# First tile's loads in buffers of their own, weight parts cut a row ahead on ScalarE and VectorE, and two engines' programs written out without loops

## What was changed

Of the first tile, units 2 and 3 get buffers of their own in space that is free until the second tile (`q_first`, `k_first`, `v_first`), and every unit's loads of q, k and v have semaphores of their own. The issuing is shared out: q and v on SyncE, k of units 0 and 1 on ScalarE, k of units 2 and 3 on GpSimd. GpSimd only loads the parts of the first layer's weights now; ScalarE rounds them (`round_w1`) and VectorE subtracts (`cut_w1`), parts 0 to 3 during the first four units, part f+2 at row H of feature f of the first tile. GpSimd's preparation of the second layer's weights begins when the last part is cut. The numbers of `keep_warm` matmuls around the first scores go from 34 and 34 to 22 and 24. The loops over pairs of tiles of ScalarE and VectorE are written out, in both layers, and TensorE's first and last tile with threaded attention are taken out of its loop.

```diff
+        q_first, k_first, v_first = (place(f"{n}_first", [P, 2, COLS], F32, at_x1 + 2 * KB * i) for i, n in enumerate("qkv"))
+        def load_first(engine, n, keys):
+            dst, src = (k_of(n), k) if keys else (q_of(n), q)
+            for i in range(SLICES):
+                head, features = 2 * n + SQ * i // D, slice(SQ * i % D, SQ * i % D + SQ)
+                engine.dma_start(dst[SQ * i:SQ * i + SQ, :].rearrange("r (g d) -> r g d", d=SQ),
+                                 of_tile(src)[0, 0, head][:, features].rearrange("(g r) d -> r g d", r=SQ)
+                                 ).then_inc((k_loaded_first if keys else q_loaded_first)[n], 32)
 SyncE
-            load_qk(0, (0, 0), 0)
-            load_qk(1, (0, 0), 1)
-            load_v(0, (0, 0), 0)
-            serve(0, (0, 0), (0, 1))
+            load_first(sp, 0, False)
+            load_first(sp, 1, False)
+            load_v_first(0)
+            load_first(sp, 2, False)
+            load_v_first(1)
+            load_first(sp, 3, False)
+            load_v_first(2)
+            load_v_first(3)
+            load_qk(UNITS, (0, 1), 0)
+            load_qk(UNITS + 1, (0, 1), 1)
+            load_v(UNITS, (0, 1), 0)
 GpSimd
-            pool.wait_ge(qk_loaded[0], QK_UNIT)
+            pool.wait_ge(k_loaded_first[0], QK_UNIT // 2)
+            load_first(pool, 2, True)
+            load_first(pool, 3, True)
+            pool.wait_ge(q_loaded_first[1], QK_UNIT // 2)
             load_w1(0)
-            cut_w1(0)
-            pool.wait_ge(qk_loaded[0], 2 * QK_UNIT)
+            pool.wait_ge(q_loaded_first[2], QK_UNIT // 2)
             load_w1(1)
             load_w1(2)
-            for i in range(1, 2 * G1):
-                if i + 2 < 2 * G1:
-                    load_w1(i + 2)
-                cut_w1(i)
+            pool.wait_ge(q_loaded_first[3], QK_UNIT // 2)
+            load_w1(3)
+            for i in range(W1_FIRST, 2 * G1):
+                pool.wait_ge(w1_loaded[i - 2], 16)
+                load_w1(i)
+            pool.wait_ge(w1_lo, 2 * G1)
 TensorE
-            with pe.Fori(0, PAIRS) as j:
-                for p in range(2):
-                    tile1(2 * j + p, p, True)
+            tile1(0, 0, True)
+            with pe.Fori(0, PAIRS - 1) as j:
+                tile1(2 * j + 1, 1, True)
+                tile1(2 * j + 2, 0, True)
+            tile1(LAST - 1, 1, True)
 ScalarE
+            def round_w1(i):
+                act.wait_ge(w1_loaded[i], 16)
+                nc.scalar.activation(w1[i // 2][:, i % 2, 0, :], w1_raw[i // 2][:, i % 2, 1, :], ACT.Copy).then_inc(w1_hi, 1)
...
                 for place, (kind, f) in enumerate(ROW):
+                    if first and kind == "H" and f - LAG + W1_FIRST < 2 * G1:
+                        round_w1(f - LAG + W1_FIRST)
...
+            load_first(act, 0, True)
+            load_first(act, 1, True)
             exps(0, PROB_AHEAD[0])
             for n in range(UNITS):
                 evac_pt_ahead(n)
                 if n + 1 < UNITS:
                     exps(n + 1, PROB_AHEAD[(n + 1) % 2])
                 evac_x(n, 0, n, 0, True)
+                round_w1(n)
...
-            with act.Fori(0, PAIRS) as j:
-                for p in range(2):
-                    tile1(j, p, True)
+            tile1(0, 0, True, True)
+            for j in range(0, PAIRS - 1):
+                tile1(j, 1, True)
+                tile1(j + 1, 0, True)
+            tile1(PAIRS - 1, 1, True)
...
-            with act.Fori(0, PAIRS - 1) as p:
+            for p in range(0, PAIRS - 1):
 VectorE
+            def cut_w1(i):
+                dve.wait_ge(w1_hi, i + 1)
+                nc.vector.tensor_tensor(w1[i // 2][:, i % 2, 1, :], w1_raw[i // 2][:, i % 2, 1, :],
+                                        f32(w1[i // 2][:, i % 2, 0, :]), ALU.subtract).then_inc(w1_lo, 1)
...
                 if n + 1 < UNITS:
                     shift(n + 1, PROB_AHEAD[(n + 1) % 2])
+                if n > 0:
+                    cut_w1(n - 1)
             cut_x(UNITS - 1, 0, UNITS - 1, True)
+            cut_w1(UNITS - 1)
```

More of the change, by code:

```diff
@@ L72, in chunk_attention_two_ffn @@
     BUILD_AT = 2
+    W1_FIRST = UNITS
     ROW = [(kind, f + lag) for f in range(F1) for kind, lag in (("H", LAG), ("O", 0))]
@@ L118, in chunk_attention_two_ffn @@
         x = place("x", [P, 2, 2, DC, COLS], F32R, at)
+        at_x1 = at + 2 * DC * KB
         y_raw = [place(f"y_raw{p}", [P, DC, COLS], F32, at + 2 * DC * KB * p) for p in range(2)]
@@ L193, in chunk_attention_two_ffn @@
         v_loaded = [sem("v_loaded_even"), sem("v_loaded_odd")]
+        q_loaded_first, k_loaded_first, v_loaded_first = ([sem(f"{a}_loaded_first{c}") for c in range(UNITS)] for a in "qkv")
         qk_turned = sem("qk_turned")
@@ L232, in chunk_attention_two_ffn, with q_of, k_of, v_of @@
         QK_UNIT, V_UNIT = 32 * 2 * SLICES, 32 * 2
-        loads = lambda unit, n, c: unit // 2 * (n - c % 2) + unit
+        loads = lambda unit, n, c: unit // 2 * (n - UNITS - c % 2) + unit
         OUTS = 16 * 2 * SUBS
+        def q_of(n):
+            return (qn if n < 2 else q_first)[:, n % 2, :]
+        def k_of(n):
+            return (kn if n < 2 else k_first)[:, n % 2, :]
+        def v_of(n):
+            return (vn if n < 2 else v_first)[:, n % 2, :]
+        def load_first(engine, n, keys):
[5 more added lines that the diff above has]
+                                 ).then_inc((k_loaded_first if keys else q_loaded_first)[n], 32)
         def steps_under(end):
@@ L278, in load_qk @@
             def load_qk(n, place, c):
-                if not isinstance(n, int) or n >= 2:
-                    sp.wait_ge(qk_turned, 2 * (n - 1))
+                sp.wait_ge(qk_turned, 2 * (n - 1))
                 for dst, src in ((qn, q), (kn, k)):
@@ L295, in load_v @@
             def load_v(n, place, c):
-                if not isinstance(n, int) or n >= 2:
-                    sp.wait_ge(attn, n - 1)
+                sp.wait_ge(attn, n - 1)
                 for b, h2 in QUADRANTS:
@@ L314, in serve, with load_v_first @@
                             load(n + c + lead, after, c + lead - UNITS)
-            load_qk(0, (0, 0), 0)
-            load_qk(1, (0, 0), 1)
-            load_v(0, (0, 0), 0)
-            serve(0, (0, 0), (0, 1))
+            def load_v_first(n):
+                for b, h2 in QUADRANTS:
+                    sp.dma_start(v_of(n)[half(h2 ^ b), :].rearrange("r (g b d) -> r g b d", b=2, d=D)[:, :, b, :],
+                                 of_tile(v)[0, 0, 2 * n + h2].rearrange("(g b r) d -> b r g d", b=2, r=CHUNK)[b]
+                                 ).then_inc(v_loaded_first[n], 16)
+            load_first(sp, 0, False)
[9 more added lines that the diff above has]
+            load_v(UNITS, (0, 1), 0)
             with sp.Fori(0, PAIRS - 1) as j:
@@ L368, in load_w1 @@
                     pool.dma_start(w1_raw[g][:, 1, 1, :].rearrange("p (f n) -> p f n", f=2), w_out1_v[g]).then_inc(w1_loaded[i], 16)
[L370 to L379, removed]
             nc.gpsimd.memset(ident[:, :], 0.0).then_inc(ready, 1)
@@ L519, in turn_probs_ahead, with before_weigh @@
                 mm.then_inc(probs_turned, 1)
-            def before_weigh(n, c):
+            def before_weigh(n, c, ahead=False):
                 pe.wait_ge(pt_ready, n + 1)
-                pe.wait_ge(v_loaded[c % 2], loads(V_UNIT, n, c))
+                if ahead:
+                    pe.wait_ge(v_loaded_first[n], V_UNIT)
+                else:
+                    pe.wait_ge(v_loaded[c % 2], loads(V_UNIT, n, c))
                 if counted(n):
@@ L527, in weigh @@
             def weigh(n, c, ahead=False):
+                values = v_of(n) if ahead else vn[:, c % 2, :]
                 for g2 in range(GROUPS // 2):
                     for b, h2 in QUADRANTS:
-                        mm = nc.tensor.matmul(weighed(ahead)[half(h2), b, chunk(g2)], vn[half(h2 ^ b), c % 2, chunk(2 * g2 + b)],
+                        mm = nc.tensor.matmul(weighed(ahead)[half(h2), b, chunk(g2)], values[half(h2 ^ b), chunk(2 * g2 + b)],
                                               pt[half(h2 ^ b), chunk(GROUPS // 2 * b + g2)], start=True, stop=True)
@@ L600, in _ @@
             pe.wait_ge(ready, 2)
-            keep_warm(34)
+            keep_warm(22)
             before_score(0, True)
             score(0)
-            keep_warm(34)
+            keep_warm(24)
             def first_hidden(f, c):
@@ L625, in _ @@
                     keep_warm(8)
-                before_weigh(n, n)
+                before_weigh(n, n, True)
                 weigh(n, n, True)
@@ L756, in relu_square, with tile1 @@
                 nc.scalar.activation(hid1[:, f % RING1, 0, :], tmp1[:, :], ACT.Copy).then_inc(h_hi, 1)
-            def tile1(j, p, more):
+            def round_w1(i):
+                act.wait_ge(w1_loaded[i], 16)
+                nc.scalar.activation(w1[i // 2][:, i % 2, 0, :], w1_raw[i // 2][:, i % 2, 1, :], ACT.Copy).then_inc(w1_hi, 1)
```

(42 more changed lines are left out.)

## What the kernel has to compute

```python
def attn(q, k, v):                    # (8, 8, 576, 64) each; chunks of 64 tokens
    q_c, k_c, v_c = (a.reshape(B, H, 9, 64, 64) for a in (q, k, v))
    s = q_c @ k_c.transpose(0, 1, 2, 4, 3) / 8
    s = np.exp(s - s.max(-1, keepdims=True))
    return ((s / (s.sum(-1, keepdims=True) + 1e-09)) @ v_c).reshape(B, H, S, D)

x = attn(q, k, v).transpose(0, 2, 1, 3).reshape(4608, 512)
h = np.maximum(x @ w_in, 0.0)         # w_in 512 x 2048
x = h * h @ w_out                     # w_out 2048 x 512
g = x @ w_gate                        # w_gate, w_val 512 x 1536
out = (g / (1 + np.exp(-g)) * (x @ w_val)) @ w_out2   # w_out2 1536 x 512
```

## The kernel as it stood

| | |
|---|---|
| median of 3 runs | 1717.22 us (1716.26 to 1718.55) |
| the profiled execution's own time | 1717.12 us |
| its span | 1715.5 us |
| TensorE matmul busy | 1689.0 us (98%) |
| VectorE busy | 873.3 us (51%) |
| ScalarE busy | 520.1 us (30%) |
| GpSimd busy | 464.7 us (27%) |
| instruction queues | 90 transfers, 1.47 MB and 37 transfers, 0.29 MB |
| chain of work that ended last | TensorE 95%, VectorE 2%, SyncE's queue 1%, ScalarE 1% |

### Profiler output for the unedited kernel

The page is one execution under the profiler, slowest core; times in us unless marked ns, Lnnn a source line. Parts: engine busy times, 40 slices in busy tenths (PEclk is TensorE's granted clock), DMA queues, the critical chain, the costliest instruction groups (busy, mean ns, idle before and its releaser), DMA issues.

```text
span 1715.5 us, 27128 instructions
## 1 busy us (share of the span) xinstructions
PE 1689.0 (98%) x9576; PEld 1379.2 (80%) x9576; DVE 873.3 (51%) x1370; ACT 520.1 (30%) x840; POOL 464.7 (27%) x710
## 2 busy tenths in 40 slices
PE   6899999999999999999999999999999999999999
PEld 5678888887888788888888888888888888888887
DVE  5653635455364536354124455565555655565552
ACT  1333333333333333333332221132212322232112
POOL 5977677667677100000400000000000000000000
PEclk7999999999999999999999999999999999999999
DMA  7534434344443322120505555535654465426521
GB/s 173 148 88 120 117 105 115 98 123 108 118 111 105 67 50 46 46 44 1 209 21 158 178 151 166 156 92 166 176 150 123 137 181 143 133 86 169 156 78 49
DMA packets 267743, 200.02 MB, mean 117 GB/s; under 512 B 202593, under 2 KB 202593, under 8 KB 265569
## 3 DMA queue, kind: packets, MB, share of 16 engines
q1 hardware_dynamic: 249248, 133.22, 30.6%
q0 software_dynamic: 17216, 56.64, 10.1%
q10 hardware_dynamic: 1152, 8.39, 1.2%
HBM read 155.19 MB, written 42.99 MB: 116 GB/s over the span
## 4 chain that ended last, share of the span: by engine, by line
PE 95%; DVE 2%; SPq 1%; ACT 1%; issue 1%; DMA 0%; DVEq 0%; ACTq 0%
PE acc L488 40%; PE hb L488 37%; PE ab L488 15%; PE ab L506 1%; PE ab L530 1%; SPq L286 1%; DMA kn<-in_k 0%; DVE tmp L930 0%; DVE hid L951 0%; ACT hid L756 0%; ACT tmp L753 0%; PE acc L517 0%; DVE total L926 0%; DVE pt L941 0%; SPq L305 0%
## 5 line engine op out<-in xcount | busy, mean ns | idle before, releaser
L488 PE MATMUL hb<-x,w 128*128 128x512 f32 x1728 | 420.8, 392 | 5.0 <-DVE pt L941 2.2
L488 PE MATMUL acc<-hid,w 128*128 128x512 f32 x1728 | 424.9, 395 | 0.3 <-DVE hid L951 0.3
L488 PEld LDWEIGHTS hb<-x,w 128*128 128x128 f32 x1728 | 323.1, 188 | 77.5 <-issue 6.8
L488 PEld LDWEIGHTS acc<-hid,w 128*128 128x128 f32 x1728 | 320.3, 188 | 69.7 <-issue 0.7
L951 DVE TENSOR_TENSOR hid<-tmp,hid 128x512 fp32r<-128x512 f32 x144 | 116.4, 808 | 407.3 <-ACT hid L756 406.4
L488 PE MATMUL acc<-w,hid 128*128 128x512 f32 x1296 | 303.7, 389 | 0.0
L488 PEld LDWEIGHTS acc<-w,hid 128*128 128x128 f32 x1296 | 243.2, 188 | 50.5
L488 PE MATMUL hb<-xc,w_slot 128*128 128x512 f32 x1008 | 246.1, 389 | 0.0
L488 PE MATMUL ab<-xc,w_slot 128*128 128x512 f32 x1008 | 246.0, 389 | 0.0
L750 ACT ACTIVATE tmp<-hb 128x512 f32<-128x512 f32 x144 | 86.0, 597 | 445.3 <-PE hb L488 445.3
L488 PEld LDWEIGHTS hb<-xc,w_slot 128*128 128x128 f32 x1008 | 189.1, 188 | 39.5 <-issue 0.2
(11 more groups left out here) (103 smaller groups left out, 1391.0 us busy)
## 6 DMA issues: line engine op xcount, KB each, us to landing
w_slot<-sums SPq DMA_DIRECT2D x384, 256.0 KB, 2.8
sums<-cut_out POOLq DMA_DIRECT2D x96, 256.0 KB, 2.9
vn<-in_v SPq DMA_DIRECT2D x144, 64.0 KB, 2.6
qn<-in_q SPq DMA_DIRECT2D x128, 64.0 KB
kn<-in_k SPq DMA_DIRECT2D x128, 64.0 KB
mid<-y_raw ACTq DMA_DIRECT2D x8, 1024.0 KB, 3.9
b_raw<-mid POOLq DMA_DIRECT2D x4, 2048.0 KB, 8.7
out<-y_out POOLq DMA_DIRECT2D x64, 128.0 KB, 2.8
```

What stands on the lines that cost most here:

```text
L488: mm = nc.tensor.matmul(dst, stat[a], mov[b], start=first and i == 0, stop=last and i == 2, skip_group_check=more)
```

## Forecast, written ahead of the run

The prediction took TensorE to bound the kernel, with only the start able to shrink: 12 to 15 us from the first tile's earlier completion plus about 5 from undisturbed VectorE, summed as 17 to 20, giving 1699 us, range 1692 to 1709.

## On the chip

Faster: a run takes 1.4% less time than it did.

The changed kernel took 1692.44 us (median of four runs, 1691.87 to 1693.56) beside 1717.07 us for the kernel before: ratio 0.9856, 95% interval 0.9839 to 0.9873. That is 24.6 us faster; the forecast was 1699, range 1692 to 1709, so the time lies at the very edge of the range. The profiled span is 1691.0 us (1715.5 before).

A forecast was written before the change was run, and what follows sets the result against it.

The forecast's parts named there:

- The gain lies at the start, and TensorE is full behind it: Whole run: TensorE has no idle time from 120 us on, so only the start can shrink; 17 to 20 us gained.
- The written-out loops bring nothing: After 120 us: freeing VectorE, ScalarE or GpSimd there does not shorten the run, so writing out loops gains nothing.
- The loads of the tile's last unit were late because they waited for a buffer and then shared the DMA engines with weight parts: First tile, before the change: last unit's q and k came at 33.18 us, after VectorE had idled 7.36 us for them.
- Loads bound by the DMA engines, 27 us, and the first tile complete at 37 to 40 us: Start, after the change: 5 MB at some 185 GB/s takes 27 us; last unit ready at 37 to 40, gaining 12 to 15.
- 7 us a unit from 6 us on: First tile's attention: VectorE needs about 7 us per unit from 6 us on, new weight subtractions included.
- GpSimd disturbs VectorE, worth 5 us in the nine rows: From 52.22 to 87.08 us TensorE lost 7.8 us; about 5 come back once GpSimd no longer disturbs VectorE.
- Weight parts arriving late: First-layer weights: ScalarE holds attention back, 2.5 us for each of twelve parts, gain lost, about 1729 us; chance of slower 0.06.

## Afterwards

### Why the forecast was right in kind and too small

The main cause: the first layer's weight parts are no longer cut on GpSimd while VectorE is on the way to TensorE's first full row. With GpSimd's cutting alone put back, the kernel took 1708.62 us instead of 1692.44, 16 of the 24.6 us. The second cause is that three engines issue the first loads instead of one: with all of them on SyncE's queue alone it took 1699.73 us, 7 us. With both put back it took 1713.59 us, ratio 0.9992 (0.9981 to 1.0003) to the kernel before.

The forecast was 1699 us, range 1692 to 1709, with 17 to 20 us gained: 12 to 15 because the first tile's attention, four units of two heads, is complete sooner, and about 5 in the nine rows of the first layer that follow. The traces have 18.1 and 6.9. That the time still lies in the range, 0.4 us from its end, is owed to the width of the range more than to the sum.

- **The gain lies at the start, and TensorE is full behind it: right.** The ninth row of the first tile was done at 87.08 us before and at 62.05 after, 25.0 us earlier; the rest of the span took 1628.4 and 1629.0 us.
- **The written-out loops bring nothing: right.** With them put back the kernel took 1692.95 us.
- **The loads of the tile's last unit were late because they waited for a buffer and then shared the DMA engines with weight parts: the first half is wrong.** SyncE's queue issued from 1.0 to 29.6 us without a gap. Four transfers took 2.0 to 3.0 us to issue, the last four 6.66, and the last unit's keys stood behind 36 other transfers. With the two old buffers kept and the issuing shared out, the kernel took 1693.38 us; with own buffers and one queue, 1699.73. The Trainium skill ("DMA: Bandwidth & Descriptors", section "Issuing engines are not separate DMA queues") says that issuing from several engines saves only the sequencer's time to initiate, and calls that usually small beside the transfer. What was saved here is such time on the queue; it was not small, some 0.5 us for each transfer of 64 KB on a quiet queue and up to 1.0 us in the kernel with one queue (four in 4.05 us), 7 us of the run. The second half fits the 6.66 us, which fell just after three weight loads of 512 KB were issued, but the weight loads were not moved alone.
- **Loads bound by the DMA engines, 27 us, and the first tile complete at 37 to 40 us: right in kind, and the term was mis-sized.** The DMA engines were busy for 0.93 of the first 20 us. But they moved 207 GB/s there, not 185 at best, and the last unit needed its own q and k, not the whole 5 MB: it had them at 22.08 us, when some 4.4 MB had moved (an estimate, 200 GB/s over 22.08 us). The tile was complete at 34.11 us, 12.0 us later. VectorE was close behind the loads: it had idled only 2.2 us for that q, and the forecast's own 7 us a unit from 6 us on gives 34. How the forecast came from 27 and 34 to 37 to 40 it does not say.
- **GpSimd disturbs VectorE, worth 5 us in the nine rows: right in mechanism, and priced in one of its two places.** The nine rows took 34.9 us before and 27.9 after, 6.9 us less. But GpSimd had disturbed the attention ahead of them as well. From its q and k to the complete tile the last unit took 19.0 us before, 12.0 after, and 19.7 with GpSimd's cutting put back, although its loads came only 0.84 us later than after the change. The forecast has no term of its own for these 7 us; of the 18.1 us the other 11.1 are the earlier loads.
- **Weight parts arriving late: did not happen.** TensorE waited 1.9 us once for the first part. ScalarE rounded a part in 1.05 us and VectorE subtracted it in 1.21.

The cause behind the 16 us is shown twice. The timeline of the kernel before has VectorE's operations end 0.54 and 0.55 us after the end of the GpSimd operation beside them, taking 2.63 and 2.87 us instead of 0.69. And when GpSimd did the same arithmetic on a spare tile, with the weights still cut by ScalarE and VectorE, the kernel took 1712.59 us, although no weight waited for that arithmetic. Only operations with both operands in SBUF, and the addition of a constant to a small SBUF tile, were slow; those with one operand in PSUM, and reductions, kept 0.67 to 0.69 us. The Trainium skill ("SBUF — State Buffer", section "SBUF: two separate sides") says why this selection: VectorE's operations with two SBUF inputs or in a two-port mode and GpSimd share one pair of ports, which the first to start holds for its whole instruction. Where GpSimd's operation began first the traces agree, by the 0.54 and 0.55 us. Where VectorE's weight subtraction began first beside the spare tile's, at 41.68 and 59.51 us, they agree too: it took 1.23 and 1.20 us, and GpSimd's subtraction 2.81 and 2.75 instead of 1.89. Three operations of the kernel before do not fit by their recorded starts: at 37.44, 55.18 and 72.65 us VectorE began 0.2 to 0.5 us before GpSimd's rounding, while GpSimd was issuing a load, and still ended 0.55 or 0.56 us after the rounding, which took its usual 1.06. That the port is the reason is the Trainium skill's word; no run here looks inside.

One thing stays open. Between 20 and 40 us TensorE's mean granted clock was 0.67 before and 0.91 after, between its levels of 1.2 and 2.4 GHz, and the 32 small matmuls that turn the probabilities took 1.97 us at 39.60 before and 1.15 after. With GpSimd's cutting put back the clock was 0.64 and they took 1.97 to 1.99 again, so about 0.8 us for each of two units may be in the 16 us by that way. With all loads on one queue, and no arithmetic on GpSimd, the clock was 0.74, with TensorE busy for 14.2 of these 20 us instead of 17.4. So the slow clock came together with TensorE's gaps, whatever made them; it was not tried apart.

### What to carry to other kernels

Before giving GpSimd elementwise work in SBUF because it is idle, see which VectorE operations run beside it: those with two SBUF operands took up to 2.9 us instead of 0.69, and moving 57 us of GpSimd's work to ScalarE and VectorE, though they are on the path, gained 16 us. At a kernel's start, look whether a queue issues without a gap; if it does, a late load stands behind the issuing of the ones ahead of it, and more buffers do not help: here they brought 1 us, and sharing the issues out 7. When two bounds are computed for one stage, check each against the piece that the next step really needs.

### What was not expected of the hardware

- The wait between the engines went by the kind of operand, not by the amount of work: in the kernel before, a VectorE addition on 8 columns took 2.08 us and ended 0.02 us after the GpSimd subtraction beside it (34.80 to 37.14 us), where an undisturbed one takes 0.17.
- It goes both ways: GpSimd's subtraction on the spare tile took 1.89 or 1.90 us in eight of 16 cases, and 2.74 to 2.81 us in the seven where it began within a VectorE weight subtraction (once 2.22, within a subtraction of hidden features).
- Four transfers of 64 KB in runs of 128 bytes took 2.0 us to issue on a quiet queue, and 6.66 us with three weight loads of 512 KB just issued.
